# Tails of two heads in one numerator tile, and both parts of the transform's single column in one operand

### Which function is being tuned?

```python
def phi(x):
    proj = np.einsum('bhsd,df->bhsf', x, w_phi)           # d 64, f 128
    proj = proj - np.max(np.abs(proj), axis=-1, keepdims=True)
    return np.concatenate([np.exp(proj), np.exp(-proj)], axis=-1)
q_p, k_p = (phi(q), phi(k))
kv = np.einsum('bhsf,bhsd->bhfd', k_p, v)
z = np.sum(k_p, axis=2)
num = np.einsum('bhsf,bhfd->bhsd', q_p, kv)
den = np.einsum('bhsf,bhf->bhs', q_p, z)[..., None] + 1e-06
x = num / den                                             # to (4, 576, 512)
...
X = np.fft.fft(np.fft.fft(x, axis=1), axis=2)
u = x + np.real(X)
# layer norm, relu(un @ w_ch1) @ w_ch2, added to u; then a second such layer
```

### Which lines change?

The 64-token tails of the two heads of a pair get a buffer of their own in which both stand side by side as one 128-column tile (as the transposes deliver them). One matmul for each half of the features multiplies this tile with the kv columns of both heads, 130 columns wide, into the bank of the even head. Of the product only each head's own rows in its own 65 columns are wanted: VectorE picks the rows of head 0 from the first 65 columns and those of head 1 from the last, all in the even head's finish. In the transform, the single column's high and low parts are laid out so that both form one operand of two weight columns; the result has two rows, and a 128-partition operand holds their high parts on rows 0 and 1 and their low parts on rows 32 and 33, against which one matmul with the alternating row replaces two. Paddings keep the later tiles at their addresses.

```diff
@@ dft_constants
     alt = np.where(k <= HD, 1.0 - 2.0 * (k % 2), 0.0)
+    alt = np.where(np.isin(np.arange(TXL + 2), (0, 1, TXL, TXL + 1))[:, None], alt, 0.0)
@@ tiles
-    den, o = at("den", [P, MT + 1], F32, o)
-    rden, o = at("rden", [P, MT + 1], F32, o)
-    qfT, o = at("qfT", [P, 2, 2, S], F32, o)
+    den, o = at("den", [P, MT + 2], F32, o)
+    rden, o = at("rden", [P, MT + 2], F32, o)
+    qfT, o = at("qfT", [P, 2, 2, MT * P], F32, o)
+    qfT_tails, o = at("qfT_tails", [P, 2, 2 * TAIL], F32, o)
...
+    ee_both, o = at("ee", [R, 2, HT, HD + 1], F32R, o)
+    o += 32
+    ee["hi"], ee["lo"] = ee_both[:, 0], ee_both[:, 1]
...
+    tx, o = at("tx", [P, NS], F32R, o)
@@ pe_num
-            for n in list(range(MT + 1))[::-1 if f else 1]:
-                r0 = P * n if n < MT else S - P
+            for n in list(range(MT))[::-1 if f else 1]:
                 last = nc.tensor.matmul(psN[a][:, (D + 1) * n:(D + 1) * (n + 1)],
-                                        qfT[:, a, f, r0:r0 + P], kv[:, a, f, :],
-                                        start=f == n == 0, stop=f == 1 and n == 0)
+                                        qfT[:, a, f, P * n:P * (n + 1)], kv[:, a, f, :],
+                                        start=f == n == 0, stop=a == 1 and f == 1 and n == 0)
+        if a == 0:
+            for f in range(2):
+                last = nc.tensor.matmul(psN[0][:, (D + 1) * MT:(D + 1) * (MT + 2)].rearrange("p (h c) -> p h c", h=2),
+                                        qfT_tails[:, f, :], kv[:, :, f, :], start=False, stop=f == 1)
         last.then_inc(num_done, 1)
@@ act_q_copy_out
-            src = psT[:, 0:2 * P].rearrange("p (f a c) -> p a f c", a=2, f=2)
-            dst = qfT[:, :, :, MT * P:S]
+            src = psT[:, 0:2 * P].rearrange("p (f c) -> p f c", f=2)
+            dst = qfT_tails[:, :, :]
@@ dve_finish
-        nd = psN[a][:, 0:(MT + 1) * (D + 1)].rearrange("p (t c) -> p t c", t=MT + 1)
-        nc.vector.tensor_scalar(den[:, :], nd[:, :, D], EPS, None, ALU.add).then_inc(den_done, 1)
+        tiles = MT if a else MT + 2
+        nd = psN[a][:, 0:tiles * (D + 1)].rearrange("p (t c) -> p t c", t=tiles)
+        nc.vector.tensor_scalar(den[:, 0:tiles], nd[:, :, D], EPS, None, ALU.add).then_inc(den_done, 1)
...
-        for s_ in range(2):
-            rows = slice(TAIL + T2 * s_, TAIL + T2 * (s_ + 1))
-            last = nc.vector.tensor_scalar(xall[0:T2, 4 + s_, b, cols], nd[rows, MT, 0:D], rden[rows, MT:MT + 1],
-                                           None, ALU.mult)
+        if a == 0:
+            for h, s_ in ((0, 0), (0, 1), (1, 0), (1, 1)):
+                rows = slice(TAIL * h + T2 * s_, TAIL * h + T2 * (s_ + 1))
+                last = nc.vector.tensor_scalar(xall[0:T2, 4 + s_, b, c + D * h:c + D * (h + 1)], nd[rows, MT + h, 0:D],
+                                               rden[rows, MT + h:MT + h + 1], None, ALU.mult)
@@ pe_stepA
-        steps = [(src[x][:, t, c0:c1], cst[mat, y][:, t, :]) for t in range(HT) for x, y in HL_]
+        if name == "CX":
+            steps = [(ee_both[:, :, t, HD], cst["cs", y][:, t, :]) for t in range(HT) for y in ("hi", "lo")]
+        else:
+            steps = [(src[x][:, t, c0:c1], cst[mat, y][:, t, :]) for t in range(HT) for x, y in HL_]
@@ pe_stepB
-            steps += [(tx[x][:, c0:c1], cst["alt", "hi"][:, :]) for x in ("hi", "lo")]
+            steps.append((tx[:, c0:c1], cst["alt", "hi"][:, :]))
@@ t_split
-        dst = {part: tx[part][0:1, :] if name == "CX" else (tsn if name[0] == "S" else tc_)[part][:, int(name[1]), :]
-               for part in ("hi", "lo")}
+        if name == "CX":
+            dst = {"hi": tx[0:2, :], "lo": tx[TXL:TXL + 2, :]}
+        else:
+            dst = {part: (tsn if name[0] == "S" else tc_)[part][:, int(name[1]), :] for part in ("hi", "lo")}
@@ GpSimd, once
-                    for part in ("hi", "lo"):
-                        nc.gpsimd.memset(f32(tx[part][:, :]), 0.0)
+                    nc.gpsimd.memset(f32(tx[:, :]), 0.0)
```

More of the change, by code:

```diff
@@ L27 @@
 T2 = HS - 2 * P
+TXL = 32
 BLK = 2 * MT + 1
@@ L156, in program @@
     for part in ("hi", "lo"):
-        ee[part], o = at(f"ee_{part}", [R, HT, HD + 1], F32R, o)
         oo[part], o = at(f"oo_{part}", [R, HT, HD], F32R, o)
+    ee_both, o = at("ee", [R, 2, HT, HD + 1], F32R, o)
+    o += 32
+    ee["hi"], ee["lo"] = ee_both[:, 0], ee_both[:, 1]
     folded_end = o
@@ L170, in program @@
     raw_end = o
-    tc_, tx, tsn = {}, {}, {}
+    tc_, tsn = {}, {}
+    tx, o = at("tx", [P, NS], F32R, o)
     for part in ("hi", "lo"):
         tc_[part], o = at(f"tc_{part}", [P, 2, NS], F32R, o)
-        tx[part], o = at(f"tx_{part}", [P, NS], F32R, o)
         tsn[part], o = at(f"ts_{part}", [P, 2, HS], F32R, o)
+    o += (4 * NS + 31) // 32 * 32
     t_end = o
@@ L522, in dve_finish @@
         need(dve, fin, n)
-        nd = psN[a][:, 0:(MT + 1) * (D + 1)].rearrange("p (t c) -> p t c", t=MT + 1)
-        nc.vector.tensor_scalar(den[:, :], nd[:, :, D], EPS, None, ALU.add).then_inc(den_done, 1)
+        tiles = MT if a else MT + 2
+        nd = psN[a][:, 0:tiles * (D + 1)].rearrange("p (t c) -> p t c", t=tiles)
+        nc.vector.tensor_scalar(den[:, 0:tiles], nd[:, :, D], EPS, None, ALU.add).then_inc(den_done, 1)
         dve.wait_ge(den_done, n + 1)
-        nc.vector.reciprocal(rden[:, :], den[:, :]).then_inc(rden_done, 1)
+        nc.vector.reciprocal(rden[:, 0:tiles], den[:, 0:tiles]).then_inc(rden_done, 1)
         dve.wait_ge(rden_done, n + 1)
@@ L529, in dve_finish @@
         cols = slice(c, c + D)
-        nc.vector.tensor_tensor(
+        last = nc.vector.tensor_tensor(
             xall[:, 0:4, b, cols].rearrange("p (t s) c -> p s t c", s=2),
@@ L642, in pe_stepA @@
         c0, c1 = {"0": (0, P), "1": (P, 2 * P), "X": (HD, HD + 1)}[name[1]]
-        dst = dft_bank(b, name)[0:c1 - c0, 0:HS if name[0] == "S" else NS]
-        steps = [(src[x][:, t, c0:c1], cst[mat, y][:, t, :]) for t in range(HT) for x, y in HL_]
+        dst = dft_bank(b, name)[0:2 if name == "CX" else P, 0:HS if name[0] == "S" else NS]
+        if name == "CX":
+            steps = [(ee_both[:, :, t, HD], cst["cs", y][:, t, :]) for t in range(HT) for y in ("hi", "lo")]
+        else:
+            steps = [(src[x][:, t, c0:c1], cst[mat, y][:, t, :]) for t in range(HT) for x, y in HL_]
         for k_, (lhsT, rhs) in enumerate(steps):
@@ L756, in t_split @@
         n = len(A_OUT) * b + A_OUT.index(name) + 1
-        dst = {part: tx[part][0:1, :] if name == "CX" else (tsn if name[0] == "S" else tc_)[part][:, int(name[1]), :]
-               for part in ("hi", "lo")}
+        if name == "CX":
+            dst = {"hi": tx[0:2, :], "lo": tx[TXL:TXL + 2, :]}
+        else:
+            dst = {part: (tsn if name[0] == "S" else tc_)[part][:, int(name[1]), :] for part in ("hi", "lo")}
         eng.wait_ge(a_done, n)
         need(eng, b_done, len(B_OUT) * b)
-        src = dft_bank(b, name)[0:1 if name == "CX" else P, 0:HS if name[0] == "S" else NS]
+        src = dft_bank(b, name)[0:2 if name == "CX" else P, 0:HS if name[0] == "S" else NS]
         if hi:
```

### What does the profiler show before the change?

The page is one execution under the profiler, slowest core; times in us unless marked ns, Lnnn a source line. Parts: engine busy times, 40 slices in busy tenths (PEclk is TensorE's granted clock), DMA queues, the critical chain, the costliest instruction groups (busy, mean ns, idle before and its releaser), DMA issues.

```text
span 1033.4 us, 17295 instructions
## 1 busy us (share of the span) xinstructions
PE 1025.5 (99%) x6116; PEld 948.5 (92%) x6116; DVE 660.5 (64%) x1156; ACT 592.5 (57%) x1036; POOL 368.2 (36%) x365
## 2 busy tenths in 40 slices
PE   8999999999999999999999999999999999999998
PEld 7999999999998989989989899899899899899897
DVE  5576776798886557665595565855567555674443
ACT  6666565676656556555556566566565565644341
POOL 5523343253153335143351333422353322631210
PEclk9899999999999999999999999999999999999999
DMA  5233121211124322323223222323225223232201
GB/s 155 58 90 80 46 68 39 70 36 25 55 83 140 87 67 82 84 73 100 72 62 102 82 73 72 88 76 103 75 69 154 68 86 102 62 122 82 62 2 61
DMA packets 101314, 80.32 MB, mean 78 GB/s; under 512 B 56944, under 2 KB 81776, under 8 KB 101232
## 3 DMA queue, kind: packets, MB, share of 16 engines
q1 hardware_dynamic: 100992, 78.91, 27.1%
q10 hardware_dynamic: 240, 0.33, 0.1%
HBM read 66.10 MB, written 4.72 MB: 69 GB/s over the span
## 4 chain that ended last, share of the span: by engine, by line
PE 97%; DVE 1%; ACT 1%; DMA 0%; issue 0%; SPq 0%; DVEq 0%
PE bank L1169 38%; PE bank L1146 34%; PE bank L414 7%; PE bank L400 6%; PE bank L358 4%; PE bank L383 3%; PE bank L646 2%; PE bank L666 2%; PE bank L352 1%; DMA rawqk<-qkT 0%; DVE amax_q L464 0%; PE bank L1107 0%; DVE shift_q L475 0%; DVE xall L1514 0%; PE bank L329 0%
## 5 line engine op out<-in xcount | busy, mean ns | idle before, releaser
L1169 PE MATMUL bank<-w2op,hid 128*128 128x512 f32 x1728 | 426.8, 392 | 0.0
L1169 PEld LDWEIGHTS bank<-w2op,hid 128*128 128x128 f32 x1728 | 321.9, 188 | 57.1 <-issue 0.3
L1146 PE MATMUL bank<-x_T,w1op 128*128 128x384 f32 x1152 | 208.8, 336 | 0.0
L1146 PEld LDWEIGHTS bank<-x_T,w1op 128*128 128x128 f32 x1152 | 201.7, 188 | 4.0 <-issue 0.3
L1146 PE MATMUL bank<-x_B,w1op 128*128 128x384 f32 x864 | 173.5, 336 | 0.0
L1146 PEld LDWEIGHTS bank<-x_B,w1op 128*128 128x128 f32 x864 | 154.2, 188 | 11.3
L1341 POOL TENSOR_TENSOR w_sums<-st_w 128x256 f32<-128x256 f32 x48 | 49.2, 1024 | 227.0 <-DVE w1op L1377 223.0
L1457 DVE SCALAR_TENSOR_TENSOR hid<-part_s,hid 128x384 fp32r<-128x384 f32 x141 | 98.1, 722 | 37.2 <-ACT hid L1453 37.1
L1398 DVE TENSOR_TENSOR w2op<-st_w,w2op 128x1024 fp32r<-128x1024 f32 x48 | 64.5, 1344 | 46.7 <-ACT w2op L1394 46.6
L1309 POOL TENSOR_TENSOR x_sums<-xraw 128x256 f32<-128x256 f32 x30 | 22.3, 765 | 196.8 <-ACT xraw L1261 125.2
L1453 ACT ACTIVATE hid<-part_s 128x384 fp32r<-128x384 f32 x141 | 73.4, 525 | 31.3 <-DVE part_s L1427 31.0
(11 more groups left out here) (183 smaller groups left out, 1608.6 us busy)
## 6 DMA issues: line engine op xcount, KB each, us to landing
st_w<-w1a SPq DMA_DIRECT2D x24, 512.0 KB, 3.4
st_w<-w2a SPq DMA_DIRECT2D x24, 512.0 KB, 3.8
st_w<-w1b SPq DMA_DIRECT2D x24, 512.0 KB, 3.4
st_w<-w2b SPq DMA_DIRECT2D x24, 512.0 KB, 3.7
v<-v SPq DMA_DIRECT2D x16, 256.0 KB, 3.1
out<-xall SPq DMA_DIRECT2D x16, 256.0 KB, 2.1
rawqk<-qkT SPq DMA_DIRECT2D x14, 288.0 KB, 4.0
rawqk<-qkT SPq DMA_DIRECT2D x14, 256.0 KB, 3.7
```

The lines of the kernel that those rows point to most:

```text
L1146: last = nc.tensor.matmul(dst, w1op[g % 2][:, a, W1OP.index(w), c, :], xop[x][:, b, c, :], start=name in ("M2", "M1", "M7") and k_ == 0, s ...
L1169: last = nc.tensor.matmul(acc[t0 + t][:, :], hid[name, g % 2][:, x, P * t:P * (t + 1)], w2op[g % 2][:, y, j, :], start=first and k_ == 0, ...
```

### How fast was the old version?

| | before |
|---|---|
| median of 3 runs | 1034.82 us (1031.38 to 1034.99) |
| the profiled execution's own time | 1035.21 us |
| its span | 1033.4 us |
| TensorE matmul busy | 1025.5 us (99%) |
| VectorE busy | 660.5 us (64%) |
| ScalarE busy | 592.5 us (57%) |
| GpSimd busy | 368.2 us (36%) |
| chain that ended last | PE 97%, DVE 1%, ACT 1% |
| of it, numerators (L414) | 7% |
| of it, transform steps (L646, L666) | 2% and 2% |

### What was expected?

The prediction took TensorE's nearly unbroken chain of passes to bound the attention and transform stages. From 1034.8 us it took 7.1, 1.6 and 1.5 us, 10.2 in all, and added 1 us handed back: 1025.5 us, range 1022.5 to 1030.5.

### Faster or slower?

Faster: a run takes 0.52% less time than it did.

The changed kernel took 1028.65 us (median of 7, 1025.59 to 1029.95) against 1032.94 us for the kernel before (7 runs, 1031.38 to 1035.39): ratio 0.9948, 95% interval 0.9931 to 0.9964. That is 4.3 us, or 0.5%; the interval of the ratio holds values on both sides of a gain of 0.5%. In a later comparison the same two kernels gave 1027.20 us (6 runs) against 1034.66 us (23 runs), ratio 0.9926 (0.9907 to 0.9946).

A forecast was written before the change was run, and what follows sets the result against it.

The forecast's parts named there:

- the summed work alone: Attention and transform stages: 10.2 us less TensorE time, all on its chain, before taking off 1 us.
- unbroken chain of TensorE passes: First 290 us or so: waits are nearly all TensorE work, so pass count and pass length decide.
- the numerators: Attention: 4 records fewer net per pair, 0.44 us each pair, 7.1 us over 16 pairs.
- the single column: Transform: 9 matmuls become 6 per batch, 12 x 0.136 = 1.6 us over four batches.
- the cosine tiles: Transform's second step: three tiles lose one matmul each per batch, 12 x 0.1225 = 1.5 us.
- a 130-column pass costs about as much as one of 65: Numerators: the weight load seems to cover the width; at double cost they save nothing, giving 1031.7 us.
- the term for what is handed back: End of attention: nearly full VectorE may not follow a shorter slot; 1 us taken off the gain.
- little room: VectorE near the end of attention, busy 14.5 and 14.9 us of 16, could hardly follow a shorter slot.
- the strongest way to the other side: Even head's longer finish holds TensorE 0.8 us in 16 slots, 12.8 us: 1037.4 us; slower by over 0.5%: 0.04.

The follow-up runs named there:

- numerator part alone: The changed kernel with the transform's edits undone, keeping the shared tail tile: 1030.52 us, ratio 0.9962 to the kernel before.
- transform part alone: The changed kernel with the numerator's edits undone, keeping the single column's joint operand: 1033.62 us, ratio 0.9992 to the kernel before.
- the kernel with the extra row later: The changed kernel with ScalarE's two extra-row copies in the last pair's slot behind the q copy: 1024.15 us, ratio 0.9921 to the kernel before.
- the changed kernel again: The changed kernel without further edits, run for a second trace and comparison: 1027.20 us, ratio 0.9926 to the kernel before.

### Why was the prediction right in direction and too large in size?

Said was 1025.5 us, 9.3 us under the 1034.8 us then known, within 1022.5 to 1030.5. Measured were 1028.65 us against 1032.94, 4.3 us less, ratio 0.9948 (0.9931 to 0.9964). The time lies in the range and the kernel is faster, but the gain is about half of what was said. That the time is in the range owes something to its width: it reached up to 1030.5 us, 5.9 us over what the summed work alone gave (1024.6 us). The gain of 0.5% lies on the border between the outcomes that were given 0.85 (faster by over 0.5%) and 0.11 (within 0.5%).

**Right: where the time is made, and the count of passes.** The prediction took the attention stage as an unbroken chain of TensorE passes and summed 7.1 us for the numerators, 1.6 for the single column and 1.5 for the cosine tiles, 10.2 us. The trace gives 10.1. The numerators of a pair went from 4.44 us (40 records in the profile) to 3.99 us (36), and the transform step with the single column from 2.45 us (18 records) to 2.06 us (15). "Unbroken" held for the kernel before (TensorE is 97% of its chain of waits) and no longer for the changed one (92%).

**Right: a 130-column pass costs about as much as one of 65.** This was read from two groups of products with v that take 1.29 us with and without a wide matmul. Measured: 0.125 us a record against 0.111. With each wide product split into two narrow ones, the pair took 4.44 us again and the kernel 1029.2 to 1029.9 us at full clock, against 1025.2. The Trainium skill, page "TensorE: Matmul & The Clock Gate", section "Back-to-back issue gap", says that the spacing of matmuls is set by both the weight load and the matmul; here the trace agrees, since doubling the columns added 0.014 us of 0.111.

**Wrong: the term for what is handed back, 1 us, in size and in place.** At full clock the kernel went from 1031.4 to 1025.2 us, so 3.9 of the 10.1 us of saved work did not arrive. The main cause is the order of work on ScalarE, an engine that was only 57% busy: TensorE now comes to some points earlier than ScalarE's queue, and waits. Three places show waits for ScalarE, 3.0 us together, the first two through its order. ("Full clock" is a mean granted TensorE clock of 0.999 or 1.000.)

- Third MLP block, 1.8 us. A partial copy of 0.39 us, which frees TensorE's bank, stood on ScalarE behind a copy that waited for a DMA transpose of 4.40 us. With that copy moved behind it, the MLP layers took 745.5 us instead of 747.3 between the first and the last of the same group of matmuls, and the wait was gone. This lies beyond the stages that the change touches; the prediction did not look there.
- Last pair's slot, 1.0 us: two copies of an extra row stood ahead of the q copy for which TensorE waited 0.8 us, and the restart took 0.2. With them behind it the wait was gone.
- Start of attention: the wait of TensorE for the second kv copy grew from 0.6 to 0.8 us, because fewer passes were left to do meanwhile: 8 records of 0.11 us each instead of 10. Here a new order did not help: with that copy put ahead of two exponentials the wait went, another of 0.6 us came a little later, and at full clock the time was 1022.8 us against 1022.4 without this move.

With the first two orders changed and nothing else, the kernel took 1022.3 and 1022.5 us at full clock, 2.8 us under the changed kernel and 9.0 us under the kernel before. The same two moves in the kernel before gave 1034.67 us against 1034.53, ratio 1.0002. So those orders had been harmless until TensorE's work shrank.

**Wrong: VectorE as the engine that would hand time back.** It was 14.5 and 14.9 us of 16 busy near the end of attention, and I read "little room" from that; the second of these stretches, from 276 us on, even lies behind the last numerators (270.8 us). It got fuller (15.3 to 15.6 of 16 us) and did not stop TensorE there. The longer finish of the even head did cause two waits of about 0.15 us, each with a restart of 0.23 us, 0.8 us in all and not the 0.8 us in each of 16 pairs, 12.8 us, that the prediction named as the strongest way to the other side. With the tails moved to the odd head they vanished, a wait of TensorE before a transform step grew from 0.1 to 0.5 us instead, and the time did not fall (1030.09 us, against 1028.65 and 1027.20 us for the changed kernel). A busy share says how full an engine is, not when its result is due.

**Not foreseen: the granted clock.** The kernel before takes 1031.4 us at full clock and around 1035.1 us in the 40 of 65 executions that have less. The base of 1034.8 us was the middle of three runs of which two were of the latter kind. How many low-clock executions fall into each side moved the measured gain from 4.3 us in one comparison to 7.5 in the next. The profile of before has one such fall: (0.33 + 0.50 + 0.02) x 4 = 3.4 us of full-clock work.

```profile
20.00:24.00 4.00, 3.45 (x32) 1.00 0.04 10
24.00:28.00 4.00, 3.95 (x24) 0.67 0.83 208
28.00:32.00 4.00, 4.00 (x21) 0.50 0.03 4
32.00:36.00 4.00, 4.00 (x38) 0.98 0.01 4
```

**Open.** The parts alone gave 3.9 us (numerators) and 0.8 us (transform) at full clock, 4.7 together, and the whole 6.2. In the one trace of the numerator part alone TensorE waits 1.2 us for a q copy at 156 us, where the changed kernel waits 0.3 us or not at all; that may be a part of it. Of the 3.9 us not received, some 3.0 are accounted for by the three places. Of the rest, the waits for VectorE's tail copies explain some: from 36 to 200 us TensorE was idle for 0.5 and 0.6 us in the changed kernel's two traces, against 0.3 us before. The 0.6 us or so that is left is no more than single executions at full clock differ (1024.71 to 1025.59 us). How much of a shorter TensorE chain the third MLP block swallows is open too: its wait was 0.8 us with the numerator part alone and 0.9 us with the transform part alone, though the first saves more than twice as much work.

### What carries over to other kernels?

When a stage is one chain of a single engine, count its passes and read one pass from the chain: that sum held to 0.1 us here, as work; as time, 6.2 of the 10.1 us arrived. Then ask of every other engine's in-order queue, also far behind the change, what it will be doing when the fast engine arrives some microseconds earlier; here a copy that waited for a DMA, standing ahead of the copy that frees a bank, cost 1.8 us far behind the changed stage. Before comparing two versions that differ by less than 1%, split their executions by granted clock.

### What did the runs show of the hardware that I had not expected?

A short wait early in a kernel may cost several times its length. In the kernel before TensorE waits 0.6 us for a copy at 23 us (and 0.8 us in the changed one), after some idle time in the first 20 us. In 40 of 65 executions the mean granted clock is low, and the time is about 3.7 us longer. Every trace of such an execution, nine over all the kernels here with a mean of 0.997 or less, has a stretch of low clock that begins between 20 and 28 us, down to 0.50 of full speed, which is 1.2 GHz instead of 2.4; the five traces with 0.998 or more have none there, though three of them have the same wait of 0.6 to 0.8 us.

With one ScalarE copy put ahead of two exponentials that wait went, none of 14 executions (10 of the kernel before, 4 of the changed one with its other moves) showed a granted clock under 0.999, and the spread of the ten was 1030.79 to 1031.83 us instead of 1031.18 to 1036.57. At full clock the move alone gives 1031.0 against 1031.4 us, so most of its worth is the clock and not the wait. That this wait as such brings the clock down is the likeliest reading and not shown: with the move TensorE is also busy throughout the 4 us from 20 to 24 us, and a wait of 0.6 us a little later (3.42 of 4 us busy from 28 to 32 us) was not followed by a fall.

The Trainium skill, page "TensorE: Matmul & The Clock Gate", section "A second HAM failure mode: psum-queue depth-cycling", tells of a kernel in which short idle times between groups of matmuls make the clock gate fall back; these runs agree in kind, with waits of 0.6 to 0.8 us at 23 us and longer ones at the third MLP block near 300 us. There the granted clock fell to 0.78 after a wait of 1.9 us and to 0.72 after one of 2.0 us (the kernel with the extra row later), and stayed at 1.00 after 1.6 us (the changed kernel again).
